# Two-head attention pairs ahead of two routed expert layers: query transposes, lower key parts, division and table placements in another order

**Trace summary.** One profiled execution on the slowest core, in us unless ns is written; L12 is line 12 of the kernel. 1 busy time (PEld: TensorE's weight loads), 2 busy tenths in 40 slices (PEclk: granted clock), 3 DMA queues, 4 the chain that ended last, 5 costly groups with the idle time before them and its releaser, 6 DMA issues. The chain is left out here.

```text
span 1535.0 us, 35008 instructions
## 1 busy us (share of the span) xinstructions
PE 1448.4 (94%) x10898; PEld 1233.8 (80%) x10898; DVE 768.1 (50%) x1396; ACT 589.0 (38%) x1025; POOL 489.3 (32%) x571
## 2 busy tenths in 40 slices
PE   6999999999789999998999999779999999999996
PEld 5888888988778888887888888558888787888885
DVE  4877778778765332334442332556223453444331
ACT  5777777777514212223232122513111332333221
POOL 2234443344772323322222332243222222222221
PEclk9999999999899999999999999889999999999998
DMA  5434334446316111113131111407111441343210
GB/s 126 113 94 103 90 89 105 100 100 203 116 50 236 67 43 43 42 37 131 57 130 36 43 42 36 136 22 271 43 43 43 143 152 50 141 152 110 73 55 26
DMA packets 180967, 141.65 MB, mean 92 GB/s; under 512 B 131244, under 2 KB 150060, under 8 KB 180273
## 3 DMA queue, kind: packets, MB, share of 16 engines
q1 hardware_dynamic: 157440, 92.67, 20.8%
q0 software_dynamic: 19936, 46.42, 9.3%
q10 hardware_dynamic: 3408, 0.10, 0.1%
HBM read 105.92 MB, written 32.67 MB: 90 GB/s over the span
## 5 line engine op out<-in xcount | busy, mean ns | idle before, releaser
L1610 PE MATMUL bank<-wts,xh 128*128 (+1 forms) x640 | 260.1, 406 | 16.4 <-DVE wts L896 10.3
L1622 PE MATMUL bank<-wts,hh 128*128 (+1 forms) x640 | 259.6, 406 | 5.1 <-DVE hl L1286 2.8
L1612 PE MATMUL bank<-wts,xl 128*128 (+1 forms) x640 | 254.1, 397 | 0.0
L1611 PE MATMUL bank<-wts,xh 128*128 (+1 forms) x640 | 253.2, 396 | 0.0
L1623 PE MATMUL bank<-wts,hh 128*128 (+1 forms) x640 | 251.1, 392 | 1.5 <-issue 1.5
L1624 PE MATMUL bank<-wts,hl 128*128 (+1 forms) x640 | 252.0, 394 | 0.2 <-issue 0.2
L820 ACT ACTIVATE hh<-bank 128x512 fp32r<-128x512 f32 x160 | 86.9, 594 | 330.1 <-PE bank L1652 330.1
L1273 DVE TENSOR_SCALAR hid<-bank 128x512 f32<-128x512 f32 x80 | 55.3, 691 | 266.9 <-PE bank L1612 255.9
L1279 DVE TENSOR_SCALAR ys<-bank,pair 128x512 f32<-128x512 f32 x80 | 59.9, 749 | 231.5 <-PE bank L1624 231.3
L621 POOL DMA_INDIRECT x_tokens<-ys,pair x43 | 44.5, 1034 | 369.1 <-DVE ys L1279 336.7
L1610 PEld LDWEIGHTS bank<-wts,xh 128*128 128x128 f32 x640 | 122.4, 191 | 42.9 <-issue 19.3
(11 more groups left out here) (278 smaller groups left out, 2526.0 us busy)
## 6 DMA issues: line engine op xcount, KB each, us to landing
raw<-in_moe_w SPq DMA_DIRECT2D x52, 1024.0 KB, 8.4
qs<-in_q SPq DMA_DIRECT2D x64, 128.0 KB
ks<-in_k SPq DMA_DIRECT2D x64, 128.0 KB
vs<-in_v SPq DMA_DIRECT2D x64, 128.0 KB
x_tokens<-xo SPq DMA_DIRECT2D x32, 256.0 KB, 4.7
wts<-raw POOLq DMA_DIRECT2D x4, 1024.0 KB, 5.8
xin<-x_tokens,pair POOLq DMA_INDIRECT x86
bins<-pair,idx POOLq DMA_INDIRECT x83
```

The costliest lines, as they stand in the source:

```text
L1610: eng.matmul(dst[:, :], xh[:, c, :], wh, start=c == 0, stop=False)
L1611: eng.matmul(dst[:, :], xh[:, c, :], wl, start=False, stop=False)
L1612: last = eng.matmul(dst[:, :], xl[:, c, :], wh, start=False, stop=c == DC - 1)
L1622: eng.matmul(b_y[:, :], hh[:, c, :], wh, start=c == 0, stop=False)
```

**Starting point.**

| | before |
|---|---|
| time, median of 3 runs | 1522.46 us |
| profiled execution, its own time | 1537.14 us |
| its span | 1535.0 us |
| TensorE busy (weight loads) | 1448.4 us, 94% (1233.8, 80%) |
| VectorE busy | 768.1 us, 50% |
| ScalarE busy | 589.0 us, 38% |
| GpSimd busy | 489.3 us, 32% |
| mean granted TensorE clock | 0.979 |

**Task.**

```python
def phi(x):
    proj = np.einsum('bhsd,df->bhsf', x, w_phi)                 # 64 -> 128 features
    proj = proj - np.max(np.abs(proj), axis=-1, keepdims=True)
    return np.concatenate([np.exp(proj), np.exp(-proj)], axis=-1)
q_p, k_p = phi(q), phi(k)
kv = np.einsum('bhsf,bhsd->bhfd', k_p, v)                       # key sums
z = np.sum(k_p, axis=2)
num = np.einsum('bhsf,bhfd->bhsd', q_p, kv)
den = np.einsum('bhsf,bhf->bhs', q_p, z)[..., None] + 1e-06
x = (num / den) -> tokens [4608, 512]

# layer 1; layer 2 is the same with its own weights and one more gate
logits = x @ w_gate + modality_bias[modality_id]
e_idx = np.argmax(logits, axis=1)                               # one expert per token
gate_w = softmax(logits)[e_idx]
out[mask] = gate_w[mask] * (np.maximum(x[mask] @ w1[e], 0) @ w2[e])
```

**Change tried.** TensorE transposes the ninth tile of the query differences into the free end of the projection bank, right behind the numerators, and the other eight ahead of both heads' key sums instead of between them. VectorE shifts the queries before the lower part of the first head's keys, and divides after the lower part of the second head's. ScalarE takes the ninth tile's exponentials first. GpSimd writes a batch's table entries one to four pairs later, two, two and one at a time (three and two for the last such batch), each time after the copy of the spread key sums (`s_kvs`), and fetches the first ids one pair later; the first gather of tokens goes behind the last `low_shared`. The lower part of the first weight piece moves from pair 30 to pair 31 on GpSimd, and that of the second to VectorE, after the last pair. The numerators wait for the division before them (`s_xo`), which the ninth transpose did before.

```diff
--- before.py
+++ after.py
@@ -38,6 +38,8 @@
 CAP = N
 SOON = 3
 PICK2 = 8
+PARTS = ((0, 1), (2, 3), (4,), ())
+LAST_PARTS = ((0, 1, 2), (3, 4), (), ())
 BINS = E * CAP + E * P
 G = 4
 GROUPS = -(-TILES // G)
@@ -251,7 +253,7 @@
         s_bk, s_bq, s_bt = sem("s_bk"), sem("s_bq"), sem("s_bt")
         s_max, s_vh = sem("s_max"), sem("s_vh")
         s_dk, s_dk1, s_dq, s_dt = sem("s_dk"), sem("s_dk1"), sem("s_dq"), sem("s_dt")
-        s_kh, s_kexp, s_kl, s_qexp = sem("s_kh"), sem("s_kexp"), sem("s_kl"), sem("s_qexp")
+        s_kh, s_kexp, s_kl, s_qexp, s_qtail = sem("s_kh"), sem("s_kexp"), sem("s_kl"), sem("s_qexp"), sem("s_qtail")
         s_c, s_vs = sem("s_c"), sem("s_vs")
         s_kv, s_kvt = sem("s_kv"), sem("s_kvt")
         s_m, s_kvs = sem("s_m"), sem("s_kvs")
@@ -546,6 +548,15 @@
                     eng.indirect_dma_start(bins[0], bass.IndirectOffsetOnAxis(ap=idx1[0:m, t:t + 1], axis=0),
                                            pair1[0:m, t, :], None).then_inc(s_binp if b < PICK else s_bin[0], 16)
 
+            def soon_ids():
+
+                eng.wait_ge(s_pick, 1)
+                eng.wait_ge(s_binp, 16 * CT * PICK)
+                for t in range(SOON):
+                    eng.indirect_dma_start(pair2[:, t, :], None, bins[0],
+                                           bass.IndirectOffsetOnAxis(ap=soon[0][:, t:t + 1], axis=0)
+                                           ).then_inc(s_soon, 16)
+
             eng.wait_ge(s_zero, 48)
             def first_rows(t):
                 eng.wait_ge(s_tq, PAIRS)
@@ -559,32 +570,28 @@
 
             for i in range(PAIRS):
                 split_v(i)
-                if i == PAIRS - 1:
-                    first_rows(0)
-                if PAIRS - 2 <= i:
-                    low(i - (PAIRS - 2))
                 if i % PPB == 1 and i > PPB:
                     sum_logits(i // PPB - 1)
                 if i % PPB == 2 and i > PPB:
                     one_hot(i // PPB - 1)
                 if i % PPB == 3 and i > PPB:
                     locate_early(i // PPB - 1)
+                if i == PAIRS - 1:
+                    low(0)
+                b, part = i // PPB - 2, (PARTS if i < PAIRS - PPB else LAST_PARTS)[i % PPB]
+                if b >= 0 and part:
+                    eng.wait_ge(s_kvs, i)
+                    place_batch(b, part)
+                if i == PAIRS - 2:
+                    eng.wait_ge(s_kvs, i)
+                    soon_ids()
                 low_shared(i)
                 if i % PPB == 1 and i > PPB:
                     mark_best(i // PPB - 1)
-                if i % PPB == 3 and PPB < i < PAIRS - 1:
-                    place_batch(i // PPB - 1, range(3))
-                if i % PPB == 0 and i > PPB:
-                    place_batch(i // PPB - 2, range(3, CT))
                 if 0 <= i - (PAIRS - PPS) < PPS:
                     high_start(i - (PAIRS - PPS))
-                if i == PAIRS - 3:
-                    eng.wait_ge(s_pick, 1)
-                    eng.wait_ge(s_binp, 16 * CT * PICK)
-                    for t in range(SOON):
-                        eng.indirect_dma_start(pair2[:, t, :], None, bins[0],
-                                               bass.IndirectOffsetOnAxis(ap=soon[0][:, t:t + 1], axis=0)
-                                               ).then_inc(s_soon, 16)
+                if i == PAIRS - 1:
+                    first_rows(0)
             for t in range(1, SOON):
                 first_rows(t)
             low(PPS - 2)
@@ -737,10 +744,13 @@
 
             def exp_q(i):
                 eng.wait_ge(s_c, i + 1)
+                if i % PPB == 2 and i > PPB:
+                    eng.wait_ge(s_read1, i // PPB)
+                tail = p_pr[:, BANK + P:BANK + 2 * P]
+                eng.activation(qp[:, 0, 8 * P:9 * P], tail, ACT.Exp)
+                eng.activation(qp[:, 1, 8 * P:9 * P], tail, ACT.Exp, scale=-1.0).then_inc(s_qtail, 1)
                 eng.activation(qp[:, 0, 0:8 * P], p_c[:, :], ACT.Exp)
-                eng.activation(qp[:, 1, 0:8 * P], p_c[:, :], ACT.Exp, scale=-1.0)
-                eng.activation(qp[:, 0, 8 * P:9 * P], p_n[:, 0:P], ACT.Exp)
-                eng.activation(qp[:, 1, 8 * P:9 * P], p_n[:, 0:P], ACT.Exp, scale=-1.0).then_inc(s_qexp, 1)
+                eng.activation(qp[:, 1, 0:8 * P], p_c[:, :], ACT.Exp, scale=-1.0).then_inc(s_qexp, 1)
 
             def route_exp(b):
                 eng.wait_ge(s_dif1, b + 1)
@@ -980,6 +990,13 @@
                                   rec.unsqueeze(3).broadcast_to([P, 2, CT, DH]), ALU.mult
                                   ).then_inc(s_xo, 1)
 
+            def low_set(i):
+
+                eng.wait_ge(s_high[i], 16)
+                cols = slice(i * PIECE, (i + 1) * PIECE)
+                eng.tensor_tensor(wts[:, 0, 1, cols], raw[:, i, :], wts[:, 0, 0, cols].bitcast(f32), ALU.subtract
+                                  ).then_inc(s_low[i], 1)
+
             def low_x(n):
                 eng.wait_ge(s_xh, n + 1)
                 eng.tensor_tensor(xl[:, :, :].rearrange("p a n -> p (a n)"), b_x[:, :],
@@ -1070,26 +1087,26 @@
 
 
             for i in range(PAIRS + 1):
+                if i % PPB == 2 and i > PPB:
+                    best_rank(i // PPB - 1)
                 if i < PAIRS:
                     shift_k(i, 0)
                     shift_k(i, 1)
                     shift_tails(i)
-                if i % PPB == 2 and i > PPB:
-                    best_rank(i // PPB - 1)
-                if i < PAIRS:
                     largest_q(i)
+                    shift_q(i)
                     low_k(i, 0)
-                    shift_q(i)
                 else:
+                    low_set(1)
                     low_x(0)
-                if i:
-                    divide(i - 1)
                 if i % PPB == 1 and i > PPB:
                     best_logit(i // PPB - 1)
                 if i % PPB == 2 and i > PPB:
                     read_ranks(i // PPB - 1)
                 if i < PAIRS:
                     low_k(i, 1)
+                if i:
+                    divide(i - 1)
                 if i % PPB == 3 and i > PPB:
                     gates(i // PPB - 1, s_gate)
                 if i == PPB * PICK + 2:
@@ -1435,6 +1452,8 @@
             def project_k(i):
                 eng.wait_ge(s_xk, i + 1)
                 eng.wait_ge(s_xq, i + 1)
+                if i:
+                    eng.wait_ge(s_qtail, i)
                 if i % PPB == 3 and i > PPB:
                     eng.wait_ge(s_read1, i // PPB)
                 project(p_pr, xk).then_inc(s_bk, 1)
@@ -1455,14 +1474,17 @@
                 eng.matmul(p_n[:, BANK + t * P:BANK + (t + 1) * P], xtt[lanes, :], wphi[lanes, :],
                            start=True, stop=True).then_inc(s_bt, 1)
 
+            def transpose_dq_tail(i):
+
+                eng.wait_ge(s_dt, i + 1)
+                eng.wait_ge(s_dk1, i + 1)
+                eng.transpose(p_pr[:, BANK + P:BANK + 2 * P], dq[:, 8, :], ident)
+
             def transpose_dq(i):
                 eng.wait_ge(s_dq, i + 1)
-                eng.wait_ge(s_dt, i + 1)
                 for t in range(8):
-                    eng.transpose(p_c[:, t * P:(t + 1) * P], dq[:, t, :], ident)
-                if i:
-                    eng.wait_ge(s_xo, i)
-                eng.transpose(p_n[:, 0:P], dq[:, 8, :], ident).then_inc(s_c, 1)
+                    last = eng.transpose(p_c[:, t * P:(t + 1) * P], dq[:, t, :], ident)
+                last.then_inc(s_c, 1)
 
             def gather_kv(i, h):
 
@@ -1547,6 +1569,8 @@
             def numerator(i, h):
                 eng.wait_ge(s_kvs, i + 1)
                 eng.wait_ge(s_qexp, i + 1)
+                if i:
+                    eng.wait_ge(s_xo, i)
                 if h == 1 and i + 1 < PAIRS:
                     eng.wait_ge(s_dt, i + 2)
                 for c in range(CT):
@@ -1588,14 +1612,15 @@
                     numerator(i - 1, 0)
                 if i:
                     numerator(i - 1, 1)
+                if i < PAIRS:
+                    transpose_dq_tail(i)
                 if i % PPB == 2 and i > PPB:
-                    eng.wait_ge(s_dk1, i + 1)
                     rank1(i // PPB - 1)
                 if i + 1 < PAIRS:
                     transpose_q(i + 1)
                 if i < PAIRS:
+                    transpose_dq(i)
                     gather_kv(i, 0)
-                    transpose_dq(i)
                     gather_kv(i, 1)
 
             used_reg = [ctx.enter_context(eng.register(f"used{r}")) for r in range(3)]
```

**Outcome.** Change in run time: -1.1%.

The changed kernel took 1505.17 us (median of 4 runs, 1502.79 to 1508.30), the kernel before 1521.96 us (4 runs, 1518.99 to 1523.63). The ratio is 0.989, with a 95% interval of 0.987 to 0.992: 12.6 to 20 us less. The forecast was 1500 us, with 1489 to 1512 as its range.

A forecast was written before the change was run, and what follows sets the result against it. The pair loop was taken as bound by a ring of waits, not one engine. Ring 12 us, placements 6 to 7, id fetches 1 to 2, weight piece 3, less 1 to 2 at the handover: about 22 us, so 1500 us, range 1489 to 1512.

The forecast's parts named there:

- the ring of waits: Pair loop: VectorE's key reduction and queue, then TensorE's key sums and next projection, then VectorE again; undisturbed turn 11.84 us.
- its new long side: Pair loop: with the division in VectorE's idle time, TensorE's side ends last; a turn of about 11.45 us.
- 12 us for the ring: Pair loop: moving the division saves 0.4 us per turn, times 31 turns, 12 us.
- 6 to 7 us for placements: Pair loop: six delays of the reduction behind table placements, that turn 1.1 us longer, go: 6 to 7 us.
- 4 to 5 us for the end of the loop: End of pair loop: 3 us from the weight piece leaving GpSimd in pair 30, 1 to 2 us at id fetches.
- the weight piece: Pair 30: with one weight piece gone from GpSimd, its subtraction takes 1.22 instead of 4.26 us, gaining 3 us.
- the id fetches: Id fetches moved behind the spread copy, where nothing from TensorE is urgent: 1 to 2 us gained.
- 1 to 2 us at the handover: Handover to the experts: 1 to 2 us lost, since the first gather is later and VectorE splits a weight piece.

**Why the prediction was right, and where its terms were off.**

A turn here is the time from VectorE's first reduction of one pair to that of the next, turn n being the one that ends with pair n, counted from 0; a plain turn is one without extra work or a wait for a load. The forecast was 1500 us, 22 us less than before.

**The main cause of the 16.8 us.** Two places in the pair loop, nearly equal in the traces. First, the division no longer stands between two reductions of the key projection on VectorE. That cuts the plain turn from 11.88 us (mean of 11.75, 11.75, 11.85 and 12.15) to 11.51: 8.8 us over the 26 plain turns. With the division alone put back in the changed kernel, the kernel took 1520.2 us instead of 1510.9, and the turns went back to 11.88 to 12.18 us. Second, at pair 30 the id fetches and the split of a weight piece no longer stand ahead of the routing entries in GpSimd's queue: that turn fell from 19.78 to 11.52 us, 8.3 us. The first is shown by a run of its own. Of the second only the fetches were moved alone (19.78 to 15.00 us); the weight piece's share is read from the traces.

The sum over the loop comes from a second profile of each kernel, with an addition that costs nothing (the kernel before took 1523.4 us with it, 1523.8 without). Both executions are near their medians, and the loops took 383.48 and 370.02 us:

| turns | before | after | difference |
|---|---|---|---|
| 26 plain turns | 308.1 | 299.3 | -8.8 |
| turn 31 (pair 30: ids, weight piece) | 19.78 | 11.52 | -8.3 |
| turn 30 (wait for keys by DMA) | 18.75 | 18.22 | -0.5 |
| turn 1 | 11.21 | 13.70 | +2.5 |
| turn 27 (choice of the first expert) | 12.16 | 13.58 | +1.4 |
| turn 4 (bias table) | 13.44 | 13.69 | +0.3 |
| loop | 383.5 | 370.0 | -13.5 |

The medians of these two kernels, 1523.4 and 1510.9 us, come from different chips and differ by 12.5 us; beside the kernel before on one chip (1524.4 us) the changed one was 13.5 us faster, an interval of 12 to 19 that overlaps the 12.6 to 20 of the main comparison. Outside the loop the step from the last pair's reduction to the first expert work took 17.35 and 17.16 us, and the expert layers 1100.6 and 1103.5 us, 2.9 us given back with no cause found.

**Right: the ring of waits and its new long side.** The forecast said that the division would fall into VectorE's idle time, that TensorE's stretch from the query shift through transposes and both heads' sums would then end last, and that a turn would be about 11.45 us. It is 11.51 in nearly every turn. With the transposes put back between the two sums, a plain turn took 11.70 us and the kernel the same time (1511.1 against 1510.9 us): their early place was not what the gain needed. It only keeps TensorE from waiting 0.20 us for a lower part that VectorE makes later. No run had the old order of query shift and lower part together with the division behind, so what the earlier query shift is worth by itself is not shown. The same holds for the ninth transpose and for the maximum of the ranks (`best_rank`), which the change also moved to the front of VectorE's turn.

**Too large by a third: 12 us for the ring.** The saving per turn was near (0.34 instead of 0.4 us), but it was multiplied by 31 turns. Five of them are ruled by something else. In turn 4 and turn 27 VectorE has extra work behind the pair, the bias table and the choice of the first expert. Before, part of it ran in the 2.2 us idle time; the division has now taken that time, and the extra work adds to the turn. With the division put back, turn 27 was 12.18 us again. VectorE in turn 27 of the changed kernel, with no idle time ahead of the reduction:

```profile
333.90 1.28 DVE L1089 TENSOR_TENSOR t_sel<-t_sel,cst 128x8 f32<-128x8 f32 x1
...
335.74 0.24 DVE L1093 TENSOR_SCALAR soon<-t_sel,cst 128x3 int32<-128x3 f32 x1
335.90 0.68 DVE L931 TENSOR_REDUCE mk<-p_pr 128x4 f32<-128x512 f32 x1
```

Turn 1 is 2.5 us longer and not in the forecast at all. TensorE has no earlier pair to work on there, and with the transposes ahead of both heads' sums it waits for the query shift with nothing to do; then its work lasts nearly twice as long as usual. First the changed kernel's second profile, then the one with the transposes put back between the sums, at the eight transposes of pair 0:

```profile
24.79 1.97 PE L1495 MATMUL p_c<-cst,dq 128*128 128x128 f32 x8 [0.85 <-DVE dq L934]
```

```profile
26.73 1.03 PE L1495 MATMUL p_c<-cst,dq 128*128 128x128 f32 x8
```

The changed kernel's first profile says why. There TensorE was idle for 1.5 us ahead of the same transposes, which took 1.97 us too, and within that time its granted clock fell to 0.50, the lower level of 1.2 GHz, where it stayed until 30 us. Two of the view's stretches (bounds, length, then busy time and instructions of TensorE, its weight loads, VectorE, ScalarE and GpSimd, granted clock, DMA share, GB/s):

```profile
22.00:23.00 1.00, 0.62 (x6) 0.62 (x6) 1.00 (x3) 1.00 (x3) 0.00 (x0) 1.00 0.16 35
25.00:26.00 1.00, 1.00 (x6) 1.00 (x6) 0.90 (x2) 1.00 (x3) 0.01 (x1) 0.50 0.49 112
```

With the transposes put back between the sums they took 1.03 us and turn 1 was 11.74 us instead of 13.70. The longer turns 4 and 27 carry the same risk: behind them TensorE waits about 2 us, and in some executions the next turn's numerator products then took 4.1 to 4.4 us instead of 2.90, with turns of 12.6 and 12.8 us in the changed kernel's first profile and none in its second.

**Wrong: 6 to 7 us for placements.** The forecast took from one late reduction, 1.1 us behind table placements, that GpSimd's placements delay TensorE's release of VectorE, six times over. In the profiled execution of the kernel before, 1537.14 us long and 15 us slower than the median, that did happen all six times: the turns at and behind three placements took 12.6 us more than in the second profile, three of them also with slow numerator products (4.4 us instead of 2.90, granted clock of the turn 0.87 to 0.88). In the second profile, of an execution of 1522.6 us, turns with three placements took 11.75 us like their neighbours. And with the placements and id fetches back in their old places, the changed kernel took 1511.3 us against 1510.9, though the ratios to the kernel before leave room for up to about 8 us. The step that failed is taking a cost of one execution, known to be slow, as a cost of every execution. Why that execution had it isn't known.

**Too small: 4 to 5 us for the end of the loop.** The forecast gave 3 us to the weight piece (a subtraction of 4.26 us that should take 1.22) and 1 to 2 us to the id fetches. Together they were 8.3 us. What was missed is the queue: the routing entries of a batch stand behind both on GpSimd, and TensorE, in order, stood 5.95 us for them while VectorE's subtraction was held up as well. Moving the placements and id fetches alone, in the kernel before, brought that turn from 19.78 to 15.00 us, which is most of the 6.3 us that this kernel gained. With those fetches back in their old place in the changed kernel, where the weight piece is gone from that pair, the turn stays at 11.50 us. The forecast's two terms were therefore not independent: with the fetches moved first, 3.5 us were left for the weight piece, and with the weight piece gone nothing was left for the fetches. Part of the 8.3 us, about 1.5 by an estimate from the key sums (4.27 us instead of 2.8 from the first head's to the second's), is TensorE at a granted clock of 0.50 after its 5.95 us of idle time.

The Trainium skill, page "SBUF — State Buffer", section "SBUF: two separate sides", says that a VectorE instruction with two SBUF inputs and a GpSimd instruction that reads SBUF hold one port pair in turn, the later one fully blocked. The trace agrees: VectorE's two-input subtraction, 1.22 us elsewhere, took 5.42 us, starting 0.19 us after GpSimd's of 4.53 us and ending 1.08 us after it.

**Not needed: 1 to 2 us at the handover.** The later first gather and the weight piece on VectorE cost nothing there (17.35 us before, 17.16 after).

**What adds up by luck.** The forecast's 22 us came from 12 + 6.5 + 1.5 + 3 less 1.5. Measured were 16.8 us, and 13.5 us in the loop of the second pair of profiles, made of 8.8 + 8.3 less about 4. The range held the time, while the placements' term belonged to one slow execution, the end of the loop was worth nearly twice its term, and the give-back lay in other turns than forecast. The ring's part was reasoned and came out; that the rest ended inside the range was luck.

**What stays open.** The clock at pair 0 is recorded as low in the changed kernel's first profile and reads 1.00 in its second, although the same transposes took 1.97 us in both; the durations are the safer sign. The wait for the keys of pair 30 was 6.0 us in one execution of the kernel before and none in another, 4.4 us in one of the changed kernel and 0.7 in another. Four loads of 1 MB each for the first expert are issued more than 20 us earlier on the same queue in both kernels; whether they cause the wait was not tested. It makes turn 30 of single profiles differ by up to 7 us (11.84 to 18.75 us).

**What to carry to other kernels.**

In a loop of pieces that wait for each other, find the engine whose queue joins two of its own waits, and move what nobody waits for soon (here a division) behind the last thing that somebody does; expect the gain to end at the next engine's chain, and expect the idle time that it fills to be missing where some turns have extra work. On an engine that serves several consumers in order, look at what small result stands behind long work: one routing entry behind id fetches and a 4.5 us split cost 8.3 us, nearly as much as the division's place in 26 turns. And compare the profiled execution's own time with the median before taking a cost from it: here the delay stood in that trace six times out of six and was absent from the next, so more rows of the same trace would not have warned, and a second profile did.

**What the runs showed of the hardware that was not expected.**

- GpSimd's indirect DMA issues (about 1 us each, 0.3 us between them) ran beside TensorE's releases and VectorE's reductions without moving them in one execution of the kernel before (11.75 us in all six turns that end behind three of them) and went with late reductions all six times in another (12.2 to 13.1 us). What decides between the two is not shown.
- TensorE at pair 0 fell to a granted clock of 0.50 (1.2 GHz) during 1.5 us of idle time with little work ahead of it, and stayed there for over 6 us in the changed kernel's first profile: eight 128x128 transposes took 1.97 us instead of 1.03 to 1.09. After 2.06 us of idle time at pair 27 it ran 72 products in 2.90 us in one execution of the changed kernel and in 4.12 us in another, where the granted clock of the turn reads 0.87.
